# One table set for exponentials and logarithms in the first batch's gates, earlier scans, a reordered input queue and a tile of u kept in quarters

**Profile.** One profiled execution on the slowest core, in us unless ns is written; L12 is line 12 of the kernel. 1 busy time (PEld: TensorE's weight loads), 2 busy tenths in 40 slices (PEclk: granted clock), 3 DMA queues, 4 the chain that ended last, 5 costly groups with the idle time before them and its releaser, 6 DMA issues.

```text
span 559.1 us, 13960 instructions
## 1 busy us (share of the span) xinstructions
PE 530.0 (95%) x5924; PEld 499.0 (89%) x5924; DVE 384.8 (69%) x696; ACT 298.7 (53%) x599; POOL 131.9 (24%) x88
## 2 busy tenths in 40 slices
PE   0999999999999999999999999999999999999997
PEld 0689878999789997899988899999999999999997
DVE  2988888879788787765768868575546735474425
ACT  5759687774877548832668746243334224143311
POOL 2004046034610015300032248212211212022110
PEclk9999999999999999999999999999999999999999
DMA  8948013052210350001700000311021201320032
GB/s 283 336 155 306 7 29 83 10 193 120 62 55 4 109 205 1 2 4 44 298 2 2 1 1 1 71 50 51 1 49 37 86 1 22 64 84 1 2 84 86
DMA packets 25137, 41.96 MB, mean 75 GB/s; under 512 B 3184, under 2 KB 17776, under 8 KB 24560
## 3 DMA queue, kind: packets, MB, share of 16 engines
q1 hardware_dynamic: 25072, 41.04, 22.8%
HBM read 31.46 MB, written 4.72 MB: 65 GB/s over the span
## 4 chain that ended last, share of the span: by engine, by line
PE 71%; DVE 11%; ACT 7%; SPq 4%; issue 3%; DMA 2%; POOL 0%; DVEq 0%; POOLq 0%
PE bank L1301 16%; PE bank L1303 15%; PE bank L1302 15%; ACT prob L756 5%; PE bank L1512 5%; PE bank L1319 4%; PE bank L1449 4%; PE bank L1401 3%; SPq L443 3%; PE bank L1365 3%; PE bank L1408 2%; PE bank L1388 2%; DMA OT<-w_theta 2%; DVE gate L900 1%; DVE nmax L1146 1%
## 5 line engine op out<-in xcount | busy, mean ns | idle before, releaser
L1301 PE MATMUL bank<-wt_h,z_h 128*128 128x384 f32 x288 | 97.3, 338 | 0.4
L1303 PE MATMUL bank<-wt_h,z_l 128*128 128x384 f32 x288 | 96.7, 336 | 0.0
L1302 PE MATMUL bank<-wt_l,z_h 128*128 128x384 f32 x288 | 96.5, 335 | 0.0
L756 ACT ACTIVATE prob<-bank,nmax 128x384 f32<-128x384 f32 (+5 forms) x96 | 60.3, 638 | 20.7 <-DVE nmax L1146 20.7
L550 POOL TENSOR_TENSOR trig<-trig,x 128x768 f32<-128x768 f32 x18 | 33.3, 1852 | 144.8 <-ACT trig L662 144.8
L1146 DVE TENSOR_REDUCE nmax<-bank 128x1 f32<-128x384 f32 (+5 forms) x96 | 54.9, 616 | 10.0 <-PE bank L1455 5.3
L992 DVE TENSOR_SCALAR turns<-bank 128x384 int32<-128x384 f32 x22 | 12.2, 554 | 64.7 <-PE bank L1303 64.6
L1301 PEld LDWEIGHTS bank<-wt_h,z_h 128*128 128x128 f32 x288 | 54.0, 188 | 1.7 <-DVE z_l L977 1.4
L1303 PEld LDWEIGHTS bank<-wt_h,z_l 128*128 128x128 f32 x288 | 54.1, 188 | 0.0
L1302 PEld LDWEIGHTS bank<-wt_l,z_h 128*128 128x128 f32 x288 | 54.0, 187 | 0.0
L1512 PE MATMUL bank<-probT,Vm 128*64 128x128 f32 x672 | 42.0, 276 | 0.7 <-DVE probT L1166 0.2
(11 more groups left out here) (176 smaller groups left out, 1408.1 us busy)
## 6 DMA issues: line engine op xcount, KB each, us to landing
V<-v SPq DMA_DIRECT2D x4, 1152.0 KB, 10.6
gate<-fT SPq DMA_DIRECT2D x12, 384.0 KB, 3.2
q<-qT SPq DMA_DIRECT2D x12, 384.0 KB, 5.8
k<-kT SPq DMA_DIRECT2D x12, 384.0 KB, 6.4
wt_raw<-w_tok SPq DMA_DIRECT2D x6, 768.0 KB, 9.1
uT<-xb SPq DMA_DIRECT2D x64, 72.0 KB, 2.1
out<-uT SPq DMA_DIRECT2D x24, 192.0 KB, 1.9
gate<-fT SPq DMA_DIRECT2D x3, 512.0 KB, 5.0
```

What stands on the lines that cost most here:

```text
L756: nc.scalar.activation(prob[:, m % 2, r, at], bank[r][:, at], ACT.Exp, bias=nmax[:, m, k:k + 1], accum_out=den[:, m // 2, which, e:e + 1]) ...
L1301: nc.tensor.matmul(o, a_h, b_h, start=start, stop=False)
L1302: nc.tensor.matmul(o, a_h, b_l, start=False, stop=False)
L1303: return nc.tensor.matmul(o, a_l, b_h, start=False, stop=stop)
```

**Starting point.**

| | us |
|---|---|
| median of 3 runs | 560.4 |
| lowest, highest | 559.73, 562.03 |
| time of the profiled execution | 560.85 |
| span of the profiled execution | 559.1 |
| TensorE busy (share of the span) | 530.0 (95%) |
| VectorE busy | 384.8 (69%) |
| ScalarE busy | 298.7 (53%) |
| GpSimd busy | 131.9 (24%) |

**Reference program.**

```python
def _attn_ref(q, k, v, f_logit):            # (4, 8, 768, 48) each
    f = 1.0 / (1.0 + np.exp(-f_logit))
    for t in range(S):
        state = f[:, :, t, :, None] * state + np.einsum('bhd,bhe->bhde', k[:, :, t], v[:, :, t])
        y[:, :, t] = np.einsum('bhd,bhde->bhe', q[:, :, t], state)

def _moe_ref(x, w_gate, wq, wk, wv, wo):    # x (4, 768, 384), E = 4, Hd = 64, top 2
    w = softmax of the two largest of x @ w_gate
    for e in range(E):
        scores = causal(scale * (x @ wq[e]) @ (x @ wk[e]).T)
        ye = softmax(scores) @ (x @ wv[e]) @ wo[e]
        out += ye weighted by w where e is among the two

def _moe2_ref(x, w_theta, w_tok_r, w_tok_i, w_ch):
    theta = x @ w_theta
    y = einsum('ts,bsd->btd', w_tok_r, x * cos(theta)) + einsum('ts,bsd->btd', w_tok_i, x * sin(theta))
    u = x + y
    return u + np.maximum(u @ w_ch, 0.0)
```

**Patch.** ScalarE loads one table set that holds both functions and takes the first batch's logarithms right behind their exponentials, the third part's inside the recurrence. VectorE's third clamp moves between the scans of the first two parts. In the input queue woT and w_theta go ahead of the first q and k, and the first V is loaded in two transfers. GpSimd's low half of wvg waits for another semaphore. The tile uT is laid out by quarters, so that a transposing transfer writes one run in each partition and an output store reads two. At a batch's end VectorE makes the next z's low half before a fold, and the next mixing waits for each bank's sum instead.

```diff
@@ -314,7 +314,7 @@
         turns = sb("turns", [P, D], I32)
         r = sb("r", [P, 2, D])
         trig = sb("trig", [P, 2, 2, D])
-        uT = sb("uT", [P, NC, T])
+        uT = sb("uT", [P, QUARTERS, NC, NT * Q])
         blocks_ctx = ExitStack()
@@ -334,6 +334,13 @@
         def trig_of(b, s):
             return x2[:, 2 + 2 * s:4 + 2 * s, :] if early(b, s) else trig[:, s % 2, :, :]
+
+        def in_quarters(group):
+            return group.rearrange("p (i n) -> p i n", i=QUARTERS // 2)
+
+        def u_of(v):
+            half, c = divmod(v, NC)
+            return uT[:, half * QUARTERS // 2:(half + 1) * QUARTERS // 2, c, :]
         consts = sem("consts")
         decay_zero, blank, floored = sem("decay_zero"), sem("blank"), sem("floored")
@@ -343,7 +350,7 @@
         slow_floored = sem("slow_floored")
         slow_blank, slow_v_in, slow_in, slow_exp = sem("slow_blank"), sem("slow_v_in"), sem("slow_in"), sem("slow_exp")
         slow_step, slow_turn, slow_pair = sem("slow_step"), sem("slow_turn"), sem("slow_pair")
-        v_in = sem("v_in")
+        v_in, v_first = sem("v_in"), sem("v_first")
         f_in, q_in, k_in = ([sem(f"{n}{p}") for p in range(PAIRS)] for n in ("f_in", "q_in", "k_in"))
         w_in = [sem(f"w_in{i}") for i in range(7)]
         w_hi, wqk_lo, wvg_lo, late_lo = sem("w_hi"), sem("wqk_lo"), sem("wvg_lo"), sem("late_lo")
@@ -393,7 +400,11 @@
                     sp.dma_start(k[:, p, :], kT[b, :, p, :]).then_inc(k_in[p], 16)
             def load_v(b):
-                sp.dma_start(V[:, :, :], v[b]).then_inc(v_in, 16)
+                if b < 1:
+                    sp.dma_start(V[:, 0:2, :], v[b][:, 0:2, :]).then_inc(v_first, 16)
+                    sp.dma_start(V[:, 2:NT, :], v[b][:, 2:NT, :]).then_inc(v_in, 16)
+                else:
+                    sp.dma_start(V[:, :, :], v[b]).then_inc(v_in, 16)
             def load_first_gates(n):
                 sp.dma_start(gate[:, :, part(n)], fT[0, :, :, part(n)]).then_inc(f_in[n], 16)
@@ -404,9 +415,9 @@
             for n in range(PARTS):
                 load_first_gates(n)
-            load_first_qk(0)
             sp.dma_start(staged(W_OT, 768), woT).then_inc(w_in[3], 16)
             sp.dma_start(staged(W_TH, 1152), w_theta).then_inc(w_in[3], 16)
+            load_first_qk(0)
             load_first_qk(1)
             load_v(0)
             load_first_qk(2)
@@ -440,12 +451,10 @@
                     sp.wait_ge(out_done, it * 16 * NT)
                 for i in range(QUARTERS):
                     for j in range(QUARTERS):
-                        sp.dma_start(uT[j * Q:(j + 1) * Q, :, i * NT * Q:(i + 1) * NT * Q],
-                                     xb[i * Q:(i + 1) * Q, j, :, :]).then_inc(x_turned, 16)
+                        sp.dma_start(uT[j * Q:(j + 1) * Q, i, :, :], xb[i * Q:(i + 1) * Q, j, :, :]).then_inc(x_turned, 16)
                 for g in range(NT):
-                    c, tokens = group_of(g)
                     sp.wait_ge(y_ready, upto(it, NT, g + 1))
-                    sp.dma_start(out[it, g], uT[:, c, tokens]).then_inc(out_done, 16)
+                    sp.dma_start(in_quarters(out[it, g]), u_of(g)).then_inc(out_done, 16)
             sp.wait_ge(out_done, B * 16 * NT)
@@ -498,7 +507,7 @@
             nc.gpsimd.partition_all_reduce(warm[:, :], halfpi[:, :], P, bass.bass_isa.ReduceOp.max).then_inc(consts, 1)
             worst_over_rows(0)
             pool.wait_ge(w_hi, 3)
-            pool.wait_ge(s_ready, NT - 1)
+            pool.wait_ge(judged, 1)
             lo(wvg_l[:, :, 0:256], wv_raw, wvg_h[:, :, 0:256], wvg_lo)
             lo(wvg_l[:, :, 256:260], graw[:, :, :], wvg_h[:, :, 256:260], wvg_lo)
             pool.wait_ge(clamped, gates(1, PAIRS))
@@ -676,19 +685,27 @@
                 nc.scalar.activation(gate[:, :, part(n)], gate[:, :, part(n)], ACT.Exp).then_inc(grown, 1)
                 decay_chunks(chunks_of(n))
-            for n in range(PARTS):
+            def exp_first(n):
                 act.wait_ge(clamped, n + 1)
                 nc.scalar.activation(gate[:, :, part(n)], gate[:, :, part(n)], ACT.Exp, scale=-1.0).then_inc(expf, 1)
-            for n in range(PARTS):
+
+            def log_first(n):
                 act.wait_ge(expf, n + 1)
                 nc.scalar.activation(gate[:, :, part(n)], gate[:, :, part(n)], ACT.Ln, bias=1.0).then_inc(logf, 1)
+
+
+            nc.scalar.preload_act_table_set("natural_log_exp_and_others")
+            for n in range(2):
+                exp_first(n)
+                log_first(n)
             shrink_first(0)
             grow_first(0)
             shrink_first(1)
+            grow_first(1)
             act.wait_ge(wth_mm, 1)
             nc.scalar.copy(staged(W_OTH, 768, 2), bank[2][:, :].rearrange("p (a n) -> p a n", a=2)[:, :, 0:D]
                            ).then_inc(wth_copied, 1)
-            grow_first(1)
+            exp_first(2)
             for it in range(B):
@@ -701,14 +718,17 @@
                             nc.scalar.copy(kTs[:, c % 2, :].rearrange("p (a h n) -> p h a n", h=2, n=64),
                                            bank[3][:, :].rearrange("p (h a n) -> p h a n", h=2, n=64)[:, :, 0:PAIRS, :]
                                            ).then_inc(kt_copied, 1)
+                        if it < 1 and c == 0:
+                            log_first(2)
                         if it < 1 and c == 2:
                             shrink_first(2)
-                            grow_first(2)
                         if c >= 1:
                             act.wait_ge(y_done, upto(it, NT, c))
                             nc.scalar.copy(xn[:, c - 1, :], ps(out_bank(c - 1))[:, 0:D]).then_inc(x_copied, 1)
                         if it < 1:
-                            if c == 3:
+                            if c == 2:
+                                grow_first(2)
+                            elif c == 3:
                                 act.wait_ge(w_in[0], 32)
                                 hi(wqk_h[:, :, :], staged(W_QK, 1536), w_hi)
                                 act.wait_ge(w_in[1], 32)
@@ -865,7 +885,7 @@
                 for v in range(NT):
                     c, tokens = group_of(v)
                     act.wait_ge(u_done, upto(it, NT, v + 1))
-                    nc.scalar.copy(uT_h[:, c, tokens], uT[:, c, tokens]).then_inc(uth_done, 1)
+                    nc.scalar.copy(in_quarters(uT_h[:, c, tokens]), u_of(v)).then_inc(uth_done, 1)
                     if it < B - 1:
                         if v == 2:
                             keep_x2(it + 1, 0)
@@ -1012,12 +1032,16 @@
                 dve.wait_ge(zh_done, upto(b, NT, s + 1))
                 lo(z_l[:, s, :, :], trig_of(b, s), z_h[:, s, :, :], zl_done)
-            for n in range(PARTS):
+            def clamp_first(n):
                 dve.wait_ge(f_in[n], 16)
                 nc.vector.tensor_scalar(gate[:, :, part(n)], gate[:, :, part(n)], floor[:, 0:1], None, ALU.max
                                         ).then_inc(clamped, 1)
+
+            clamp_first(0)
+            clamp_first(1)
             dve.wait_ge(consts, 13)
             scan_first(0)
+            clamp_first(2)
             scan_first(1)
             scale_first_q(0)
             scale_first_k(0)
@@ -1232,9 +1256,8 @@
             def add_relu(b, v):
-                c, tokens = group_of(v)
                 dve.wait_ge(ch_done, upto(b, NT, v + 1))
-                nc.vector.scalar_tensor_tensor(out=uT[:, c, tokens], in0=ps(v)[:, 0:HALF], scalar=0.0, in1=uT[:, c, tokens],
+                nc.vector.scalar_tensor_tensor(out=u_of(v), in0=in_quarters(ps(v)[:, 0:HALF]), scalar=0.0, in1=u_of(v),
                                                op0=ALU.max, op1=ALU.add).then_inc(y_ready, 1)
             def turn_blocks(b, s):
@@ -1265,33 +1288,34 @@
                 def add_x(v):
-                    c, tokens = group_of(v)
                     dve.wait_ge(mix_done, upto(it, NT, v + 1))
                     if v == 0:
                         dve.wait_ge(x_turned, (it + 1) * 16 * QUARTERS * QUARTERS)
-                    nc.vector.tensor_tensor(uT[:, c, tokens], ps(v)[:, 0:HALF], uT[:, c, tokens], ALU.add).then_inc(u_done, 1)
+                    nc.vector.tensor_tensor(u_of(v), in_quarters(ps(v)[:, 0:HALF]), u_of(v), ALU.add).then_inc(u_done, 1)
                 def u_lo(v):
                     c, tokens = group_of(v)
                     dve.wait_ge(uth_done, upto(it, NT, v + 1))
-                    lo(uT_l[:, c, tokens], uT[:, c, tokens], uT_h[:, c, tokens], utl_done)
+                    lo(in_quarters(uT_l[:, c, tokens]), u_of(v), in_quarters(uT_h[:, c, tokens]), utl_done)
                 if it < B - 1:
                     fold_first(it + 1, 0)
                 add_x(0)
                 for v in range(1, NT):
+                    if v == NC:
+                        u_lo(v - 1)
                     add_x(v)
-                    u_lo(v - 1)
-                    if v == NC and it < B - 1:
```

(14 more changed lines are left out.)

**Estimate beforehand.** The prediction took w_theta's landing, through the theta matmuls, to set the recurrence's start, with TensorE hardly waiting afterwards. Terms 2.8 + 0.3 + 0.4 + 0.3 + 0.4 - 0.1 = 4.1 us gave 556.3 us, range 554.3 to 558.8.

**Outcome.** Faster: a run takes 0.89% less time than it did.

The changed kernel takes 555.94 us (median of 4; 554.98 to 556.57) beside 560.61 us for the kernel before. The medians lie 4.67 us apart. The ratio is 0.9911, with a 95% interval of 0.9887 to 0.9934, which stands for 5.0 us less (3.7 to 6.3). The profiled spans differ by 4.3 us (559.1 and 554.8); the traced execution of the changed kernel is the slowest of its four, at 556.57 us.

The account below looks back on a forecast made before the run.

Parts of the forecast that it names:

- 3.3 us of queue time: Opening's input queue: first q and k, 1.05 MB at 316 GB/s, go behind woT and w_theta; 3.3 us before overlap.
- That 2.8 us: Opening: w_theta lands sooner and scaled k is ready before theta matmuls end, so the recurrence starts 2.8 us sooner.
- Table loads in the later batches: Later batches: the table loads that vanish lie where TensorE is busy, so they gain nothing.
- z order and wvg: Earlier z_lo and earlier low half of wvg: about 0.4 us together, estimated from TensorE gaps of a few tenths.
- The xn copy ahead of the third part's exponential: Third part's grow now follows the xn copy, freeing about 0.3 of a 0.71 us wait.
- After the first batch's mixing: A 0.80 us wait after the first batch's mixing shrinks by perhaps 0.4, through shorter transposing transfers.
- Third low half of u: End of the kernel: low half of u made before the fourth sum saves 0.28 us.
- Output stores: Output's pieces of half the size may cost 0.1 us.
- The other side: Later q, k and V delay scaling and first outputs, split output rows lengthen last stores: 561 us; no separate chance given.

Follow-up runs that it names:

- the kernel where TensorE waited 4.48 us: Changed kernel with woT and w_theta behind the first part's gates alone, first part's scaling ahead of the second part's logarithm and scan: 557.57 us, ratio 0.9933.
- the next kernel: Weights behind the first part's gates alone, as in the 557.57 us kernel, plus five matmuls of constants and the last sum in its own tile: 556.97 us, ratio 0.9935.

**Why the prediction was right.**

The forecast was 556.3 us for a measured 555.94, and its main mechanism held. Several of its small terms were wrong and cancelled, which was luck: forecast was 2.8 + 0.3 + 0.4 + 0.3 + 0.4 - 0.1 = 4.1 us, and the trace has, term by term, 2.73 for the opening, 0.17 lost again in the first phase, 0.44 after the first batch's mixing, 1.26 for the z order, 0.44 for the order and layout of u, 0.43 lost at the last store, together 4.3.

**The main cause: the start of the recurrence is the later of two ends, and the change moved both.** TensorE's first scores need the end of the theta product, which waits for w_theta, and the scaled k, which waits for clamp, exponential, logarithm and scan. The prediction saw both, 0.7 us apart, and gave 2.8 us from 3.3 us of queue time, shortened by an estimate for overlap. With the queue reordered alone the scores started 0.39 us sooner, with the gates' order and the table set alone 0.29, with both 2.97, and that kernel took 558.15 us (ratio 0.9965) and kept 2.9 us to the end of its span. In the whole change it is 2.73 us of 4.3.

**That 2.8 us was met within 0.1 is partly luck.** The prediction took the theta product at a fixed 6.76 us. w_theta landed 2.99 us sooner, but the product took 7.02 us in the traced execution. In four more kernels with this opening, each with one small edit elsewhere, it took 5.51 to 7.02 us, the first scores came 2.96 to 4.34 us sooner than in the kernel before, and 2.65 to 3.57 us was left at the first product with wvg.

**How much of the new order on ScalarE and VectorE is needed is open.** The table set alone had the scaled k ready at 18.77 us, and the theta matmuls end at 18.69 us in the changed kernel. The queue order and the table set without the rest would by these two numbers come within a few tenths of the same start; this is an estimate, and it was not run.

**Table loads in the later batches: nothing, as predicted.** With the common table set alone, ScalarE did 10.8 us less and the kernel took 560.54 us, ratio 0.9993 (0.9983 to 1.0003). In its trace TensorE's shift stayed the same within 0.06 us from the second recurrence to the end: the loads lay where TensorE was busy.

**z order and wvg, predicted 0.4 us together: mis-sized.** The earlier low half of z was worth 1.26 us: 1.14 over three batch changes (shifts from -3.00 to -4.14; with the old order put back the shift stood still, -3.51 to -3.43) and 0.12 within the last mixing. The prediction counted gaps of a few tenths in all; each of the three steps alone was 0.3 to 0.4 us.

The earlier low half of wvg gave nothing: ahead of the first product with wvg TensorE waited 0.39 us for GpSimd before and waits 0.47 us for VectorE now, and that product starts 2.65 us behind the transposes instead of 2.57. The obvious suspect is this, VectorE's clamps before and after, and GpSimd's subtraction after:

```profile
41.59 2.21 DVE L894 TENSOR_SCALAR gate<-gate,floor 128x768 f32<-128x768 f32 x4
```

```profile
38.85 3.78 DVE L914 TENSOR_SCALAR gate<-gate,floor 128x768 f32<-128x768 f32 x4
```

```profile
39.60 2.09 POOL L505 TENSOR_TENSOR wvg_l<-prob,wvg_h 128x768 fp32r<-128x768 f32 x1 [8.73 <-issue]
```

Four clamps that took 2.21 us now take 3.78, because one that begins during the subtraction takes 2.19 instead of 0.61. But the earlier start does not make the difference: all four kernels in which wvg kept its old place show the same 3.78 us too, and three of them the same wait of 0.47 us. Nor is the slow clamp shown to cost time: in the kernel with seven matmuls of constants ahead of the theta product all four clamps took 0.61 us, and TensorE still waited 0.44 us for VectorE there. The wvg edit was not tried by itself.

**The xn copy ahead of the third part's exponential, predicted 0.3 us: nothing.** Its wait of 0.71 us went, but the shift of TensorE stayed at -2.73 us over the first recurrence. Waits of 0.34 us (no releaser shown) and 0.19 us came in its place; in three other kernels with this order TensorE waited 0.2 to 0.5 us for the third part's scaled k, whose exponential is now behind the copy. That this exponential is the cause was not tried by itself.

**After the first batch's mixing, predicted 0.4 us: 0.40.** The wait went from 0.80 to 0.40 us. With the old layout of uT it was 0.69 us, so the layout makes most of it.

**Third low half of u, predicted 0.3 us: 0.26** by putting the old order back. The whole step up to that place was 0.56 us; the z order makes 0.12 of the rest and the layout about 0.15.

**Output stores, predicted +0.1 us: +0.4.** They land 2.3 us after their issue instead of 1.9, and the end waits for the last. With the last store alone read from one run of 1536 bytes per partition it landed in 1.9 us again and the end came 0.40 us sooner. This direction was right and the size four times too small.

The other side, that later q, k and V would hold up scaling and outputs, did not come: the second part's scaling of q waited 0.18 us for its landing, and the first outputs only for their mask (0.28 us, as before).

**What to carry to other kernels.**

Where one engine starts at the later of two arrivals, edits to either alone show nothing; read both ends in the timeline, and judge them as one edit. Then ask how far each end has to move: past the point where the other binds, a sooner end is not used. A wait of 0.3 us at a place that repeats is worth more than its row suggests. When a wait changes its name instead of going, look at the kernels without the edit before blaming it. If TensorE is idle in an opening until data land, matmuls of constants that end just before the landing are worth trying: here seven of them, with the last store's tile changed too, started the first scores 2.5 us sooner and took 553.73 us, and eleven, which ran over, saved 1.7 us there and nothing in the time.

**What the runs showed of the hardware.**

- The theta product took 5.51 to 7.10 us in the eleven traces where TensorE had been idle before it, and 4.03 to 4.14 us in the three behind matmuls of constants. The weight loads of the changed kernel show two speeds, 0.64 us apart and then closer:

```profile
16.28 0.34 PEld L1374 LDWEIGHTS bank<-OT 128*128 128x128 f32 x1 [0.30 <-issue]
16.92 0.34 PEld L1374 LDWEIGHTS bank<-OT 128*128 128x128 f32 x1 [0.30 <-issue]
17.56 0.51 PEld L1374 LDWEIGHTS bank<-OT 128*128 128x128 f32 x2 [0.30 <-issue]
```

  The same matmuls are 0.32 us apart behind the matmuls of constants, so 0.64 us is the spacing of the lower level (1.2 GHz) and 0.32 that of the upper (2.4 GHz). The page lists a granted clock of 1.00 for the whole opening, and 0.9 or above in every slice, but the trace has no record of the clock before 17.54 us, where the spacing halves; in the kernel before, the first record is at 20.01 us. A 1.00 ahead of the first record says nothing. When the step comes differs between runs, and moves the first scores by 1 us and more with it. The Trainium skill, TensorE: Matmul & The Clock Gate, "What's actually happening", says that an idle engine's clock is halved until work has gone on, and that the moment varies between runs; these spacings agree.
- The granted clock fell to 0.50 at 20.34 us in the kernel where TensorE waited 4.48 us from 16.8 us on, and the 32 matmuls behind the wait took 1.95 us instead of 1.14. With a wait of 4.67 us in the next kernel it fell at 22.05 us, 0.6 us after the wait, and they took 1.47 us.
- A table load cost 1.28 us, and the activation behind it started at once (load at 10.83 us, first logarithm at 12.12 us in the kernel before). The Trainium skill, ScalarE: Activation LUTs, "What ACT_TABLE_LOAD costs", adds about 1.38 us of drain for every switch of the set; no such gap is in this trace.
- A VectorE clamp over 128x768 took 0.61 us, but 2.18 to 2.20 us in the eleven traces where one began during GpSimd's subtraction for wvg (1.87 to 2.20 us). In the other three traces none began during it, and none was slow. No run moved this alone.
- TensorE had idle times of up to 1.23 us in the first recurrence that the trace puts on no engine and no transfer: 13 of 0.17 us or more, in eight of the fourteen traces, at different places. In each of the 13, work resumed 1.2 to 1.65 us after the end of a 16 KB packet of q8, a queue that the page calls instruction, and such packets come 3 to 8 us apart there. This points to TensorE waiting for its own instructions; no run tried it, so the cause is not shown.
